# Plain products for a second pair of tiles, VectorE instead of GpSimd for the sums, and a new order of a few steps

## The diff under test

Steps 0 and 1 are both plain, step 1 in the order OWN, ACROSS, DOWN, BOTH, so seven products begin with step 2. The outputs of step 0 are consumed in the order OWN, ACROSS, DOWN, BOTH and dealt between the eight products of step 1. GpSimd no longer makes sums of weights or of rows: VectorE makes them, one per product. The statistics, additions and splits of the second group's rows are spread over later steps. The last two blocks of group 1's transform use other PSUM banks and places in the order, and in steps 3 to 6 the transposes stand behind one output triple each, not both ahead of all.

```diff
-MADE = ((OWN, DOWN, ACROSS, BOTH), (OWN, BOTH, DOWN, ACROSS))
-TAKEN = (OWN, BOTH, DOWN, ACROSS)
+PLAINS = 2
+MADE = ((OWN, DOWN, ACROSS, BOTH), (OWN, ACROSS, DOWN, BOTH), (OWN, BOTH, DOWN, ACROSS))
+TAKEN = ((OWN, ACROSS, DOWN, BOTH), (OWN, BOTH, DOWN, ACROSS))
+LAST_USE = ((4, 5, 6, 7), (2, 3, 6, 7))
 F_OF, T_OF = {OWN: 0, DOWN: 1, ACROSS: 0, BOTH: 1}, {OWN: 0, DOWN: 0, ACROSS: 1, BOTH: 1}
-SHARES = (2, 2, 2, 2, 2, 1, 1)
+SHARES, PLAIN_SHARES, TURN_SHARES = (2, 2, 2, 2, 2, 1, 1), (2, 1) * 4, (1, 1, 2, 2, 1, 1, 1)
+ROW_SETS = {(QP - 1, 1): 0, (QP - 1, 2): 1, (QP - 1, 4): 2, (QP - 1, 5): 3, (QP - 1, 6): 4, (QP, 1): 5, (QP, 3): 6}
 SET_OF = ((0, 2), (5, 6))
 TURN_AT = {3: (0, 0), 4: (0, 2), 5: (1, 0), 6: (1, 2)}
 
 
...
+def order_of(q):
+
+    return MADE[min(q, PLAINS)]
+
+
+def consumed(q):
+
+    return TAKEN[q > 0]
 
 
...
-            weight_sums(1)
             for c in range(KC):
                 add_mirrored(0, c)
             pool.wait_ge(cen_ok, TH)
             for n in range(TH, GT):
                 pool.tensor_scalar(centred_at(n), xa[:, TILES[n], 0:DM], mv_b[:, 2 * n:2 * n + 1], rstd[:, n:n + 1], ALU.subtract, ALU.mult).then_inc(cen_ok, 1)
-            last_differences(0)
-            weight_sums(2)
             for c in range(KC):
                 add_mirrored(1, c)
-            for q in range(3, QP):
-                weight_sums(q)
-            first_differences(1)
-            last_differences(1)
-            for q in range(QP, QP + 3):
-                weight_sums(q)
-            for n in range(TH, GT):
-                store_mirrored(n)
-            for q in range(QP + 3, PAIRED):
-                weight_sums(q)
-            for n in range(GT, GT + TH):
+            for n in (*range(TH, GT), *range(GT, GT + TH)):
                 store_mirrored(n)
...
+            for j, region in enumerate(order_of(1)):
+                if j == 0:
+                    upper1(8)
+                    act.wait_ge(first_sums, 2)
+                    upper_set(1, raw[5])
+                elif j == 1:
+                    upper1(9)
+                    act.wait_ge(last_sums, 1)
+                    upper_set(3, raw[3])
+                elif j == 2:
+                    upper1(10)
+                    upper2(2)
+                    upper_set(4, raw[4])
+                else:
+                    upper1(11)
+                act.wait_ge(prod_ps, PLAIN + 2 * j + 2)
+                rectified(1, region, hidden_bank(1, 2 * j)[:, 0:HN])
             act.wait_ge(last_sums, 2)
             upper_set(5, raw[6])
-            for q in range(1, PAIRED + 1):
...
-                        upper1(p)
+                    if sets_before(q) + k + 4 < sets_before(PAIRED):
+                        upper1(sets_before(q) + k + 4)
...
+                    if q in (2, 4):
+                        if k == 3:
+                            deviations(q // 2)
+                        elif k > 3:
+                            normalised(GT + TH * (q // 2 - 1) + k - 4)
+                    if (q, k) in ROW_SETS:
+                        upper_later(ROW_SETS[q, k])
...
+            def weight_sum(q, j):
+
+                done = 4 * (q - PLAINS)
+                if j == 0:
+                    dve.wait_ge(m1_in[q % 2], 16 * (q // 2 + 1))
+                elif j > 1:
+                    dve.wait_ge(msum_ok, done + (1 if j == 2 else 3))
+                w, sums = m1_raw[:, q % 2], m1_sum[:, q % 2]
+                in0, in1, to, how = ((w[:, 0:2, P:2 * P], w[:, 2:4, P:2 * P], sums[:, 0], ALU.add),
+                                     (w[:, 0:2, 0:P], w[:, 0:2, P:2 * P], sums[:, 2], ALU.subtract),
+                                     (sums[:, 0], w[:, 0:2, 0:P], sums[:, 1], ALU.subtract),
+                                     (w[:, 2:4, 0:P], sums[:, 1], sums[:, 3], ALU.subtract))[j]
+                dve.tensor_tensor(to, in0, in1, how).then_inc(msum_ok, 1)
+
+            def first_difference(g, j):
+
+                if j == 0:
+                    dve.wait_ge(raw_ok, 14 if g else 8)
+                    dve.tensor_tensor(raw[4], raw[3], raw[0], ALU.subtract).then_inc(first_sums, 1)
+                else:
+                    dve.wait_ge(raw_ok, 8 * (g + 1))
+                    dve.wait_ge(first_sums, 2 * g + 1)
+                    dve.tensor_tensor(raw[5], raw[2], raw[4], ALU.subtract).then_inc(first_sums, 1)
+
+            def last_difference(g, j):
+
+                dve.wait_ge(first_sums, 2 * g + 2)
+                in0, in1, to = (raw[2], raw[3], raw[3]) if j == 0 else (raw[1], raw[5], raw[6])
+                dve.tensor_tensor(to, in0, in1, ALU.subtract).then_inc(last_sums, 1)
...
             evacuate(1, 0)
             lower1(3)
             lower_first_rows(0, range(DC))
+            lower_g(0, OWN, hidden_bank(0, 0)[:, 0:HN])
+            evacuate(1, 1)
+            lower_g(0, DOWN, hidden_bank(0, 2)[:, 0:HN])
+            lower_first_rows(1, range(DC))
+            evacuate(1, 2)
             lower1(4)
-            lower_g(0, OWN, hidden_bank(0, 0)[:, 0:HN])
-            lower_g(0, DOWN, hidden_bank(0, 2)[:, 0:HN])
-            evacuate(1, 1)
-            evacuate(1, 2)
-            lower_first_rows(1, range(DC))
-            dve.wait_ge(raw_ok, 8)
-            dve.tensor_tensor(raw[4], raw[3], raw[0], ALU.subtract).then_inc(first_sums, 1)
+            add_back(1, 0)
             lower1(5)
-            dve.wait_ge(first_sums, 1)
-            dve.tensor_tensor(raw[5], raw[2], raw[4], ALU.subtract).then_inc(first_sums, 1)
             lower_g(0, ACROSS, hidden_bank(0, 4)[:, 0:HN])
-            lower_set(PIECES + 1, 1, raw[5])
+            first_difference(0, 0)
+            lower2(0)
             lower1(6)
+            first_difference(0, 1)
             lower_g(0, BOTH, hidden_bank(0, 6)[:, 0:HN])
-            lower2(0)
-            add_back(1, 0)
-            lower_set(PIECES + 2, 3, raw[3])
+            lower2(1)
             lower1(7)
-            lower_set(PIECES + 3, 4, raw[4])
+            for j, region in enumerate(order_of(1)):
+                if j == 0:
+                    for i in range(3):
+                        weight_sum(2, i)
+                    lower1(8)
+                    last_difference(0, 0)
+                    lower_set(PIECES + 1, 1, raw[5])
+                elif j == 1:
+                    lower1(9)
+                    weight_sum(2, 3)
+                    lower_set(PIECES + 2, 3, raw[3])
+                    last_difference(0, 1)
+                elif j == 2:
+                    lower1(10)
+                    lower2(2)
+                    lower_set(PIECES + 3, 4, raw[4])
+                else:
+                    lower1(11)
+                lower_g(1, region, hidden_bank(1, 2 * j)[:, 0:HN])
             lower_set(PIECES + 4, 5, raw[6])
-            for q in range(1, PAIRED + 1):
+            for q in range(PLAINS, PAIRED + 1):
                 for k in range(PRODUCTS):
...
+                        lower1(sets_before(q) + k + 4)
                     if k == 0:
...
-                    if k == 3:
+                    if k < 4 and q + 1 < PAIRED:
+                        weight_sum(q + 1, k)
+                    if q in (2, 4) and k < TH:
+                        statistics(GT + TH * (q // 2 - 1) + k, GT + TH * (q // 2 - 1) + k)
+                    if q == 3 and 1 <= k < KC:
+                        add_back(1, k)
+                    if q in (2, 4) and k == TH - 1:
+                        norm(q // 2)
+                    if q == QP - 2 and k in (1, 4):
+                        first_difference(1, k // 4)
+                    if k == 2:
+                        lower_g(q, OWN, psum)
+                    elif k == 3:
...
                         lower_g(q, ACROSS, across_sum)
-                    if q == 1 and 1 <= k < KC:
-                        add_back(1, k)
-                    if q == 1 and k >= KC:
-                        statistics(GT + k - KC, GT + k - KC)
-                        if k == KC + TH - 1:
-                            norm(1)
-                    if q == 2 and k == 0:
-                        invert(1)
-                    if q == 2 and k >= KC:
-                        if k < KC + TH:
-                            statistics(GT + k, GT + k)
-                        else:
-                            norm(2)
-                    if q == 4 and k == 0:
-                        invert(2)
-                    if q == QP - 1:
-                        lower_later(k)
-                    if q == QP and k >= KC + 1 and k < KC + 1 + TH:
-                        finish(k - KC - 1)
...
+                    if q == QP and k >= 4:
+                        finish(k - 4)
+                        if k == 6:
+                            finish(3)
+                    if q == QP + 1 and k < 2:
+                        finish(4 + k)
...
                     pe.wait_ge(z_sb, b + 1)
+                elif b or j == 2:
+                    pe.wait_ge(t_ok, i + TWO if b else i + 1)
```

(153 more changed lines are left out.)

32 lines of the change are left out of this document (7 added, 25 removed).

## What the kernel has to compute

```python
X = np.fft.fft(x, axis=1)            # x: 2 x 768 x 512, float32
X = np.fft.fft(X, axis=2)
mixed = np.real(X)
u = x + mixed
un = (u - mean(u)) / np.sqrt(var(u) + 1e-06)     # over the 512 features
ch = np.maximum(un @ w_ch1, 0.0) @ w_ch2         # 512 -> 2048 -> 512
return u + ch
```

## Baseline

| what | before |
|---|---|
| median of three | 622.69 us (622.41 to 622.78) |
| profiled execution | 620.9 us, its span 619.1 us |
| PE busy | 575.5 us (93%) |
| DVE busy | 418.7 us (68%) |
| ACT busy | 271.5 us (44%) |
| POOL busy | 185.7 us (30%) |
| 350 to 355 us: PE / DVE / POOL busy | 1.14 / 5.00 / 3.45 us, granted clock 0.89 |
| 355 to 360 us: PE / DVE / POOL busy | 4.10 / 5.00 / 4.92 us, granted clock 0.76 |
| 360 to 365 us: PE / DVE / POOL busy | 2.41 / 5.00 / 4.61 us, granted clock 1.00 |

### Its profile

One profiled execution on the slowest core, in us unless ns is written; L12 is line 12 of the kernel. 1 busy time (PEld: TensorE's weight loads), 2 busy tenths in 40 slices (PEclk: granted clock), 3 DMA queues, 4 the chain that ended last, 5 costly groups with the idle time before them and its releaser, 6 DMA issues.

```text
span 619.1 us, 11081 instructions
## 1 busy us (share of the span) xinstructions
PE 575.5 (93%) x3146; PEld 498.7 (81%) x3147; DVE 418.7 (68%) x1082; ACT 271.5 (44%) x651; POOL 185.7 (30%) x216
## 2 busy tenths in 40 slices
PE   3899999999989999999999679999999999999994
PEld 2799998988867888888567568888887889999983
DVE  4988779888863584423897797655888676655543
ACT  3588776665412463211225545354345334333320
POOL 5665545503700001000324372111632242222001
PEclk9999999999999999999999999999999999999998
DMA  6967733695555454611301111121021332221002
GB/s 165 172 142 154 153 83 79 232 390 200 203 203 190 171 170 150 232 34 34 133 4 68 69 69 69 68 69 68 19 83 35 103 138 68 69 69 68 2 1 103
DMA packets 69454, 70.13 MB, mean 113 GB/s; under 512 B 43104, under 2 KB 51424, under 8 KB 68896
## 3 DMA queue, kind: packets, MB, share of 16 engines
q1 hardware_dynamic: 64528, 55.60, 30.1%
q0 software_dynamic: 3440, 11.32, 4.8%
q10 hardware_dynamic: 1440, 2.64, 1.4%
HBM read 56.66 MB, written 12.89 MB: 112 GB/s over the span
## 4 chain that ended last, share of the span: by engine, by line
PE 70%; DVE 18%; ACT 4%; issue 4%; DMA 2%; DVEq 0%; ACTq 0%; POOL 0%; SPq 0%
PE bank L2495 19%; PE bank L2443 16%; PE bank L2313 10%; PE bank L2286 9%; DVE parts L1721 4%; PE bank L2149 3%; ACT arena L894 2%; PE bank L2158 2%; PE bank L2190 2%; PE bank L2298 1%; DMA x_all<-sorted_x 1%; PE bank L2172 1%; PE bank L2122 1%; DVE small L1919 1%; PE bank L2174 1%
## 5 line engine op out<-in xcount | busy, mean ns | idle before, releaser
L2495 PE MATMUL bank<-parts 128*128 128x512 f32 x576 | 154.1, 398 | 10.1 <-DVE parts L1721 9.9
L2443 PE MATMUL bank<-parts 128*128 128x384 f32 x678 | 136.4, 337 | 0.8 <-DVE mid L2082 0.4
L2443 PEld LDWEIGHTS bank<-parts 128*128 128x128 f32 x678 | 121.0, 188 | 11.5 <-DVE parts L1721 1.4
L2495 PEld LDWEIGHTS bank<-parts 128*128 128x128 f32 x576 | 106.6, 189 | 27.8 <-issue 8.7
L1721 DVE TENSOR_TENSOR parts<-arena,parts 128x256 fp32r<-128x256 f32 (+3 forms) x164 | 108.5, 685 | 5.8 <-ACT parts L1108 3.5
L2313 PE MATMUL bank<-parts 128*128 128x512 f32 x312 | 77.3, 399 | 1.5 <-DVE parts L1721 1.2
L2286 PE MATMUL bank<-parts 128*128 128x512 f32 x312 | 75.1, 395 | 0.8 <-DVE parts L1721 0.6
L2286 PEld LDWEIGHTS bank<-parts 128*128 128x128 f32 x312 | 57.5, 188 | 13.0 <-issue 1.2
L2313 PEld LDWEIGHTS bank<-parts 128*128 128x128 f32 x312 | 57.0, 188 | 13.5 <-DVE parts L1721 1.6
L1122 ACT ACTIVATE parts<-mid 128x384 fp32r<-128x384 f32 x45 | 23.6, 525 | 87.3 <-DVE mid L2076 38.2
L1108 ACT ACTIVATE parts<-arena 128x256 fp32r<-128x256 f32 x109 | 43.8, 407 | 23.2 <-PE bank L2443 23.2
(11 more groups left out here) (277 smaller groups left out, 893.9 us busy)
## 6 DMA issues: line engine op xcount, KB each, us to landing
arena<-in_moe_w_ch SPq DMA_DIRECT2D x32, 512.0 KB, 3.3
mid<-in_moe_w SPq DMA_DIRECT2D x16, 512.0 KB, 5.7
arena<-in_moe_w SPq DMA_DIRECT2D x16, 512.0 KB, 6.8
arena<-in_k SPq DMA_DIRECT2D x16, 192.0 KB, 3.1
arena<-in_q SPq DMA_DIRECT2D x16, 192.0 KB, 4.0
mid<-in_v SPq DMA_DIRECT2D x16, 192.0 KB
x_all<-folded_y SPq DMA_DIRECT2D x6, 512.0 KB, 4.8
x_all<-sorted_x ACTq DMA_DIRECT2D x10, 258.0 KB, 2.8
```

The costliest lines, as they stand in the source:

```text
L2443: last = pe.matmul(o[:, 0:HN], wc[:, w % RING, c, :], xc[:, x, c, :], start=(begins and c == 0 and wc is m1_hi and xc is cT_hi), stop=(end ...
L2495: last = pe.matmul(OUT_BANK[tile][:, :], x[:, region, P * t:P * t + P], w[:, F % M2_RING, :], start=(begins and x is g_hi and w is m2_hi), ...
```

## A guess before measuring

TensorE was taken to bound the kernel, from about 365 us busy almost without a break. Added product 1.0, opening -6 and later gaps -2 summed to -7 us: 615.7 us, range 611.5 to 620.5.

## Timing with the edit

Change in run time: -1.3%.

The kernel after takes 614.14 us (median of four, 612.64 to 615.11) against 622.55 us before: a ratio of 0.987, interval 0.984 to 0.989. That is 8.4 us less. The two profiled executions are only 6.3 us apart, with spans of 612.8 and 619.1 us. The profiled one of before was quicker (620.9 us) than all four behind its median (621.54 to 622.78), that of after (614.61 us) was not.

A forecast was written before the change was run, and what follows sets the result against it.

The forecast's parts named there:

- the opening: Start of the layer: about 8.7 us lost to TensorE waits and slow output matmuls, about 6 us expected back.
- the later deadline: Step 1 needs no row sums, so VectorE's additions, splits and row differences get a whole step more; no separate size.
- the added product: One more product on TensorE, its start to the next group's start, costing 1.04 us.
- The later gaps: After the opening: a 0.99 us wait at a turn, 1.10 and 1.67 us in two stretches; about 2 of 3.8 back.
- The weight sums on VectorE: Four operations a step, some 1.6 us per 16 us step, claimed to fit off the path.
- The feared way to a slower end: Weight sums ahead of lower parts make TensorE wait half a microsecond in 13 steps: about 626 us, slower at 0.08.

## Looking back

### Why the prediction was right, and where it was wrong

The prediction was 615.7 us, a range of 611.5 to 620.5 and faster with a chance of 0.88. The kernel took 614.14 us against 622.55 us. Total and direction were right; one term had the wrong sign and another was too small, and they largely cancelled. That the total came out so near is in part luck.

**The main cause.** GpSimd's sums held VectorE up, and VectorE's lower parts held TensorE up, above all in the opening, from the first plain product to step 2. With all sums on VectorE and nothing else changed the kernel took 614.12 us, against 623.07 us for the kernel before in the same comparison, which is the whole gain, and the opening took 35.67 us instead of 40.49. When GpSimd was then given additions that nobody reads, the kernel took 618.35 us (in the places of the weight sums) and 619.12 us (in those of the row sums), against 621.88 us for the kernel before in that comparison; in the second case the opening took 41.30 us. Before, single subtractions on VectorE took up to 2322 ns; after, at most 959. The prediction named this effect, but only as the lesser partner of the later deadline.

**The opening.** The prediction saw 8.7 us lost there (waits of 3.86 and 3.48 us, slow matmuls of 1.4 us) and expected 6 us back against 1.0 us for the added product, so 5 us net. The trace shows 8.5 us net: from the first plain product to step 2 it is 40.49 us before and 32.03 after. The term was mis-sized, because it counted TensorE's remaining waits too high (one of 1.52 us was left) and left out the wait of 1.73 us for a turned block in the middle of step 0. That wait is in every kernel with the old order of the transform's last blocks and in none with the new. The granted clock from 345 to 370 us was 0.93 before and 1.00 after, and the first six output matmuls took 1.55 us instead of 2.90. The plain step and the new order matter here too: with them and GpSimd's sums put back the opening still took 31.89 us (617.98 us in all, against 623.07 before), while with seven products, the old order and VectorE's sums it took 35.67. A plain step without the new order was not run, so the two aren't separated.

**The later gaps.** The prediction expected 2 us back of 3.8 us lost at a turn, around the row sums and around the turned rows. In fact the part from step 2 to the last matmuls grew from 227.54 to 230.29 us, 2.75 us the other way. This is the step that failed. The wait around the row sums shrank as argued, but the change also normalised the second group's rows three products later and put output triples between the turns. TensorE then waited 1.10 and 1.78 us for the rows, and 0.46 us after each of four turned pairs. With the rows' work back at its old places the kernel took 611.26 us; with both turns ahead of the triples and the old shares of triples, and the rows left late, 612.15 us. That is why the change as a whole is no faster than the move of the sums alone (614.14 and 614.12 us): the plain step and the new order gained 3.6 us in the opening (32.03 against 35.67 us), and the rest was 3.2 us longer (230.29 against 227.14 us).

**The weight sums on VectorE.** That four operations a step would fit off the path was right. Their 56 operations cost it 23.7 us, and yet VectorE's busy time over the whole span fell from 418.7 to 414.0 us. Its subtractions of 256 elements went from 544 to 425 ns in the mean, 57.7 to 43.4 us in all; other shorter operations and one step fewer of seven products gave the rest. With the move of the sums alone its busy time was 419.9 us, about as before. The feared way to a slower end, half a microsecond of waiting in each step, did not occur: from 500 to 590 us TensorE was busy all 90 us in both kernels.

**The rule behind it.** What was slowed in this case had two inputs in SBUF. VectorE's lower-part operations that read PSUM and one SBUF tensor took 544 to 558 ns before and 543 to 558 after, and one beside a GpSimd subtraction of 2.04 us took 0.54 us. The Trainium skill says this in "SBUF — State Buffer", section "Who interferes with whom": a VectorE instruction with two SBUF inputs contends with a GpSimd instruction that reads SBUF, one with at most one SBUF input (outside the two-port modes) does not. The traces agree with it. The summary of rules on the same page of the Trainium skill ("Summary: rules for kernel authors") says that the second of the two to issue fully blocks until the first ends. The 6.03 us for three subtractions beside GpSimd's subtractions of 1.82 to 2.17 us, with the sums back on GpSimd, fit it.

**What stays open.** The medians moved by 8.4 us and the profiled executions by 6.3; for the move of the sums alone it was 8.95 us and 5.3. The traces so account for the smaller figures only. The other executions of before had granted clocks of 0.985 to 0.992 in the mean against 0.993 in the profiled one, those after had 0.993 to 0.997. No trace of one of the slower-clocked executions was taken, so where they lost the time isn't shown.

### What to carry to other kernels

Work moved to an engine that is otherwise idle isn't free when it reads the same memory as the engine that is busy: look at the longest, not only the mean, duration of one shape, and whether it stretches beside the other engine's rows. Moving such work back to the busy engine can cost that engine almost nothing: here, with the sums moved alone, 66 added operations of about 31 us in all left its busy time at 419.9 us, from 418.7. When several reorderings come together, build each alone: here two of them took back about what the others had gained in the opening.

### What was not expected of the hardware

Additions of 256 elements on GpSimd whose results nobody uses, six in step 1 and twelve in step 6, cost a kernel of 614 us about 5 us, and by the trace the six did it: the opening grew from 35.67 to 41.30 us, the rest did not grow. Beside the same additions of mirrored rows five of VectorE's subtractions took 5.47 us in that kernel and 3.09 us without the six, where a GpSimd addition took 5.09 us in their place. A short VectorE operation beside a long one of GpSimd took about as long as the long one: 256-element subtractions averaged 2.0 us (6.03 us for three) beside GpSimd operations of 1.82 to 2.17 us. An order meant to fill waits, an output triple between two transposes, made four waits of 0.46 us that weren't there with the transposes together.
